# Another order of the second attention part beside the first chunk of token work

**Profiler page.** How to read it: one execution, slowest core, us unless ns; L and a number is a source line. 1 busy time by engine, 2 the same in 40 slices (tenths; PEclk the granted TensorE clock), 3 DMA queues, 4 the chain that set the end, 5 groups by cost and what they waited for, 6 DMA issues and landing times.

```text
span 751.1 us, 13078 instructions
## 1 busy us (share of the span) xinstructions
PE 730.0 (97%) x4852; PEld 637.0 (85%) x4852; DVE 327.6 (44%) x687; ACT 301.1 (40%) x813; POOL 163.8 (22%) x253
## 2 busy tenths in 40 slices
PE   4889999999999999999999999999999999999998
PEld 3658888988888887888898999999899999999997
DVE  6878876777677535725312221312221131213111
ACT  4767867777768666634431111211111111111110
POOL 6798121202122151425760000000000000000000
PEclk9999999999999999999999999999999999999999
DMA  7984455454543310002440102101010210111001
GB/s 136 224 191 75 97 126 119 96 124 109 112 86 103 93 56 28 29 21 88 144 116 11 43 1 43 42 0 26 16 42 0 42 42 0 18 24 43 0 1 42
DMA packets 165458, 48.98 MB, mean 65 GB/s; under 512 B 142496, under 2 KB 159392, under 8 KB 165408
## 3 DMA queue, kind: packets, MB, share of 16 engines
q1 hardware_dynamic: 128704, 43.99, 23.4%
q10 hardware_dynamic: 36704, 4.34, 3.8%
HBM read 34.98 MB, written 9.37 MB: 59 GB/s over the span
## 4 chain that ended last, share of the span: by engine, by line
PE 87%; DVE 4%; DMA 3%; ACT 2%; issue 1%; SPq 1%; POOL 0%; ACTq 0%; DVEq 0%
PE bank L1394 28%; PE bank L1396 27%; PE bank L1395 27%; PE bank L1452 2%; PE bank L1415 2%; DMA probs_dram<-probs_blocks 1%; PE bank L1552 1%; ACT probs L835 1%; DMA probs_t<-probs_dram 1%; PE bank L1564 1%; POOL w_l L729 0%; DVE probs L1149 0%; SPq L532 0%; DVE neg_max L1159 0%; DMA stage<-in_moe_w_ch_dram 0%
## 5 line engine op out<-in xcount | busy, mean ns | idle before, releaser
L1361 DVE SCALAR_TENSOR_TENSOR h_l<-bank,h_h 128x384 fp32r<-128x384 f32 x96 | 53.5, 557 | 289.4 <-ACT h_h L1086 289.3
L1086 ACT ACTIVATE h_h<-bank 128x384 fp32r<-128x384 f32 x96 | 47.2, 491 | 317.7 <-PE bank L1396 317.7
L1396 PE MATMUL bank<-ut_h,w_l 128*128 128x384 f32 x384 | 129.4, 337 | 0.0
L1394 PE MATMUL bank<-ut_h,w_h 128*128 128x384 f32 x384 | 129.3, 337 | 0.0
L1395 PE MATMUL bank<-ut_l,w_h 128*128 128x384 f32 x384 | 128.9, 336 | 0.0
L1396 PE MATMUL bank<-w_h,h_l 128*128 128x512 f32 x288 | 113.7, 395 | 0.0
L1395 PE MATMUL bank<-w_l,h_h 128*128 128x512 f32 x288 | 113.5, 394 | 0.0
L1394 PE MATMUL bank<-w_h,h_h 128*128 128x512 f32 x288 | 112.0, 389 | 0.0
L1394 PE MATMUL bank<-xs_h,wk_h 128*128 128x256 f32 x288 | 83.6, 290 | 0.2
L1395 PE MATMUL bank<-xs_l,wk_h 128*128 128x256 f32 x288 | 81.1, 282 | 0.0
L1396 PE MATMUL bank<-xs_h,wk_l 128*128 128x256 f32 x288 | 81.0, 281 | 0.0
(11 more groups left out here) (122 smaller groups left out, 1152.4 us busy)
## 6 DMA issues: line engine op xcount, KB each, us to landing
stage<-in_moe_w_ch_dram SPq DMA_DIRECT2D x16, 512.0 KB, 3.3
out_dram<-result SPq DMA_DIRECT2D x18, 256.0 KB, 2.0
u_tile<-result SPq DMA_DIRECT2D x80, 48.0 KB, 2.0
probs_dram<-probs_blocks SPq DMA_DIRECT2D x12, 240.0 KB, 2.5
probs_t<-probs_dram SPq DMA_DIRECT2D x36, 80.0 KB, 2.1
k_raw<-in_k_dram ACTq DMA_DIRECT2D x64, 40.0 KB, 2.3
q_raw<-in_q_dram SPq DMA_DIRECT2D x64, 40.0 KB, 2.2
q_raw<-in_q_dram SPq DMA_DIRECT2D x64, 32.0 KB, 2.1
```

What stands on the lines that cost most here:

```text
L1086: act.activation(h_h[:, m % KRING, :], h_bank[m % 2][:, 0:C2], ACT.Relu).then_inc(hh_done, 1)
L1361: dve.scalar_tensor_tensor(h_l[:, m % KRING, :], h_bank[m % 2][:, 0:C2], 0.0, h_h[:, m % KRING, :].bitcast(F32), op0=ALU.max, op1=ALU.subt ...
L1394: pe.matmul(dst, lhs[0], rhs[0], start=start, stop=False)
L1396: return pe.matmul(dst, lhs[1], rhs[0], start=False, stop=stop)
```

**Starting point.**

- time, median of 3 runs: 754.15 us (752.09 to 756.03)
- profiled execution: 752.84 us, span 751.1 us
- TensorE busy: 730.0 us (97%)
- VectorE, ScalarE, GpSimd busy: 327.6, 301.1, 163.8 us
- TensorE busy in 0 to 40 us: 26.50 of 40 us
- in 40 to 70 us: 27.54 of 30 us, mean granted clock 0.94
- in 70 to 120 us: 48.39 of 50 us
- from 120 us on: 627.54 of 631 us
- chain that ended last: TensorE 87%, VectorE 4%, DMA 3%, ScalarE 2%

**Computes.**

```python
def _attn_ref(q, k, v):                      # q, k, v: (4, 8, 576, 64)
    scores = scale * np.matmul(q, k.transpose(0, 1, 3, 2))
    scores = np.where(masks[None, :, :, :], scores, -1000000000.0)
    scores = scores - np.max(scores, axis=-1, keepdims=True)
    attn = np.exp(scores)
    attn = attn / (np.sum(attn, axis=-1, keepdims=True) + 1e-09)
    return np.matmul(attn, v)

def _moe_ref(x, mu_k, mu_r, w_k, w_v, w_r):  # x: (4, 576, 512), d_ff 1024
    x_prev = np.concatenate([np.zeros((B, 1, D)), x[:, :-1, :]], axis=1)
    xk = mu_k * x + (1.0 - mu_k) * x_prev
    xr = mu_r * x + (1.0 - mu_r) * x_prev
    k = np.maximum(xk @ w_k, 0.0)
    v = k * k @ w_v
    r = 1.0 / (1.0 + np.exp(-(xr @ w_r)))
    return r * v

def _moe2_ref(x, U, V, w_ch1, w_ch2):        # rank 32, d_ff 2048
    h = x.transpose(0, 2, 1) @ U @ V
    u = x + h.transpose(0, 2, 1)
    return u + np.maximum(u @ w_ch1, 0.0) @ w_ch2
```

**Modification.** In the order of part 1's attention, on all engines: the block of scores of pair (1,2) is drained by VectorE before the transposes of pair (1,3), the transposes of (1,2) come before the scores of (1,1), and the normalisation of (1,2) comes before the scores of (1,3); TensorE moves its units 2 and 3 each one place ahead and does the values of index 1 before the scores of (1,3). The products D of (1,2) and (1,3) come one slot later. VectorE does the normalisation of (1,3), the transposes A of (2,0) and the copy of D (1,1) ahead of the mix in slot 5. ScalarE loads the exponential's table for chunk 0 after that slot's attention copy. GpSimd makes chunk 1's input for r before the last piece of w_r is split. In SyncE's loop the values that follow the product of p = 1 are loaded 4 slots behind it, where it was 1; this holds for all parts. Some loads of keys move on ScalarE's queue.

```diff
--- before.py
+++ after.py
@@ -99,13 +99,13 @@
 
 LATER = {"A": [-13, -6, -5, -4], "B": [-7, -4, -1, 1], "T": [-5, -2, 0, 4], "D": [-1, 1, 3, 6]}
 THIRD_ONE = dict(LATER, A=[-10, -6, -5, -4])
-FIRST_ONE = {"C": [None, None, 5, 6], "D": [None, 5, 6, 7]}
+FIRST_ONE = {"C": [None, None, 5, 6], "D": [None, 5, 7, 8]}
 SECOND_ONE = {"A": [-5, -4, -3, -1], "B": [-4, -3, -1, 1], "C": [-2, 0, None, None], "T": [None, None, 0, 4], "D": [-1, 1, 3, 6]}
 MOVED_FROM = nth(2, 2)
 KEYS_BY_SCALAR = FIRST_KEYS + [divmod(n, PAIRS) for n in range(MOVED_FROM, NPART * PAIRS)]
 
 Q_BEHIND = [4, 1, 3, 3]
-V_BEHIND = [1, 1, 3, 1]
+V_BEHIND = [1, 4, 3, 1]
 SLOT_OF = {}
 for k in range(1, NPART):
     for p in range(PAIRS):
@@ -130,7 +130,7 @@
 
 def normalised_in(slot):
 
-    return sorted([(k, p) for (st, k, p), n in SLOT_OF.items() if st == "C" and n == slot + 1])
+    return sorted([(k, p) for (st, k, p), n in SLOT_OF.items() if st == "C" and k > 1 and n == slot + 1])
 
 
 LAST_SLOT = max(SLOT_OF.values())
@@ -164,7 +164,7 @@
 UNITS = [("k", 0), ("k", 1), ("k", 2), ("k", 3), ("r", 0), ("r", 1), ("k", 4), ("k", 5), ("k", 6), ("k", 7)]
 
 FIRST_UNITS = 4
-V_AFTER = [[[], [], [], [], [1], [], [], [2, 3], [4], [5, 6, 7]]] + [[[], [], [], [0, 1], [], [2], [], [3], [4], [5, 6, 7]]] * (NC1 - 3)\
+V_AFTER = [[[], [], [], [], [], [], [], [2, 3], [4], [5, 6, 7]]] + [[[], [], [], [0, 1], [], [2], [], [3], [4], [5, 6, 7]]] * (NC1 - 3)\
     + [[[], [], [], [0], [1], [2], [], [3], [4], [5, 6, 7]]] * 2
 assert NUNIT == len(UNITS)
 
@@ -642,7 +642,7 @@
                 ns = [nth(k, p) + buffers for late in sorted(set(later)) for k, p in pairs_in(st, slot - late) if later[p] == late]
                 return [n for n in ns if n < NPART * PAIRS]
 
-            for slot in range(UNIT["r", 1], LAST_SLOT + 4):
+            for slot in range(UNIT["r", 1], LAST_SLOT + 6):
                 for k, p in pairs_in("T", slot):
                     probs_to_dram(k, p)
                 for n in behind("A", slot, RAWS, Q_BEHIND):
@@ -777,9 +777,13 @@
             pool.wait_ge(zeroed, 2)
             for t in range(KT):
                 mix_r(0, t)
-            for n in SPLIT_ORDER[3:]:
+            for n in SPLIT_ORDER[3:-1]:
                 split_both(n)
-            for c in range(1, NC1 - 1):
+            for t in range(KT):
+                mix_r(1, t)
+            split_both(SPLIT_ORDER[-1])
+            low_xr(1)
+            for c in range(2, NC1 - 1):
                 make_xr(c)
 
             wait_drained(pool, LAST_D)
@@ -973,7 +977,7 @@
                         wait(act, unit_mm, c * NUNIT + n + 1)
                         wait(act, x2_done, (c - 1) * T1 + m + 1)
                         act.activation(sig[:, m, :], unit_bank[n % 2][:, :], ACT.Sigmoid).then_inc(unit_out, 1)
-                        if m == T1 - 1 and c < MIX_CHUNK - 1:
+                        if m == T1 - 1 and 0 < c < MIX_CHUNK - 1:
                             act.activation(unused[:, :], zeros[:, :], ACT.Exp)
                     if last and n in (6, 8):
                         split_high(FIRST2 + EARLY2 + (n - 6) // 2)
@@ -983,6 +987,8 @@
                                 attention(*step)
                         else:
                             attention_slot(c * NUNIT + n)
+                            if (c, n) == (0, UNIT["r", T1 - 1]):
+                                act.activation(unused[:, :], zeros[:, :], ACT.Exp)
                         if n == NUNIT - 2 and c > 0:
                             high_x(1, c + 1)
                     else:
@@ -1035,31 +1041,31 @@
             attention("C", 0, 2)
             high_first(0)
             first_shift(1)
-            load_keys(1, 1, range(2, 3))
+            load_keys(1, 1, range(2, 4))
             first_shift(2)
             attention("C", 0, 3)
             high_first(1)
             high_first(2)
-            load_keys(1, 1, range(3, 4))
-            load_keys(1, 2, range(2))
+            load_keys(1, 2, range(1))
             first_shift(3)
             om_for_r(0, 0)
             high_first(3)
-            load_keys(1, 2, range(2, 4))
+            load_keys(1, 2, range(1, 3))
             mu_for_r(0, 0)
             relu(0, 0)
             high_sq(0, 0)
             relu(0, 1)
+            load_keys(1, 2, range(3, 4))
             shift_for_r(0, 1)
             shift_for_r(0, 2)
             shift_for_r(0, 3)
             relu(0, 2)
+            high_sq(0, 1)
             first_exps(1, 0)
-            high_sq(0, 1)
             load_keys(1, 3, range(2))
+            high_sq(0, 2)
             first_exps(1, 1)
             load_keys(1, 3, range(2, 4))
-            high_sq(0, 2)
             relu(0, 3)
             high_sq(0, 3)
             attention("C", 1, 0)
@@ -1271,15 +1277,17 @@
                     for k, p in pairs_in("T", slot + n):
                         normalise(k, p)
                         turn_probs(k, p)
+                    early = [("A", 2, 0), ("D", 1, 1)] if (c, n) == (0, UNIT["r", T1 - 1]) else []
+                    if early:
+                        normalise(1, 3)
+                    for step in early:
+                        attention(*step)
                     for t in range(KT):
                         if not last and n == MIX_SLOT[c][t]:
                             mix(c + 1, t)
-                    soon = slot + n == FIRST_ONE["C"][3] - 1
-                    if soon:
-                        normalise(1, 3)
                     steps = steps_in(slot + n) if c < MIX_CHUNK else []
                     for step in steps:
-                        if step[0] != "D" or n < NUNIT - 1:
+                        if step not in early and (step[0] != "D" or n < NUNIT - 1):
                             attention(*step)
                     if n == NUNIT - 1:
                         square(c, M1 - 1)
@@ -1288,7 +1296,7 @@
                                 attention(*step)
                         if not last:
                             low_xk(c + 1)
-                    if c < MIX_CHUNK and not soon:
+                    if c < MIX_CHUNK:
                         for k, p in normalised_in(slot + n):
                             normalise(k, p)
                     elif c >= MIX_CHUNK:
@@ -1334,23 +1342,24 @@
             mix(0, 1)
             mix(0, 2)
             low_first(1).then_inc(first_low, 1)
+            attention("D", 0, 3)
             low_first(2).then_inc(first_low, 1)
-            attention("D", 0, 3)
             mix(0, 3)
             low_first(3).then_inc(xkl_done, 1)
             attention("A", 1, 0)
             attention("A", 1, 1)
             square(0, 0)
             attention("B", 1, 0)
+            square(0, 1)
+            attention("A", 1, 2)
             attention("B", 1, 1)
-            square(0, 1)
             normalise(1, 0)
-            attention("A", 1, 2)
             normalise(1, 1)
             square(0, 2)
+            attention("B", 1, 2)
             attention("A", 1, 3)
-            attention("B", 1, 2)
             attention("D", 1, 0)
+            normalise(1, 2)
             attention("B", 1, 3)
             for c in range(NC1):
                 chunk(c)
@@ -1594,16 +1603,17 @@
                 first_unit(1, t)
             first_unit(0, KT - 1).then_inc(unit_mm, 1)
             first_unit(1, KT - 1).then_inc(unit_mm, 1)
+            unit(0, 2)
             attention("B", 1, 0)
-            unit(0, 2)
+            unit(0, 3)
             attention("B", 1, 1)
-            unit(0, 3)
             unit(0, FIRST_UNITS)
             attention("C", 1, 0)
             attention("B", 1, 2)
             values(0, 0)
             attention("D", 1, 0)
             attention("C", 1, 1)
+            values(0, 1)
             attention("B", 1, 3)
             for c in range(NC1):
                 chunk(c)
```

**Predicted.** TensorE was taken to bound the kernel, busy for 730.0 of 751.1 us. The terms summed as 754.15 - 1.7 - 1.2 + 1.2 = 752.45 us, with a range of 749.4 to 755.2 us.

**After the run.** Change in run time: +1.8%.

The change makes the kernel slower: 768.84 us (766.94 to 771.13, 4 runs), where the kernel before took 755.09 us (752.09 to 758.85, 4 runs) beside it. The ratio is 1.0181, with a 95% interval of 1.0125 to 1.0236. The profiled execution took 768.34 us, its span is 766.6 us. The profiled execution of the kernel before took 752.84 us, one of its quicker ones, so the two traces lie 15.5 us apart where the medians lie 13.75 us apart.

The account below looks back on a forecast made before the run.

Parts of the forecast that it names:

- strongest way to slower: Load of (2,0)'s values: a 3 us wait plus half clock costs 4.5 instead of 1.2 us, ending at 755.7 us.
- 1.2 us won at pair (2,3): TensorE's 1.20 us wait for (2,3)'s probabilities goes, as value loads ahead of their store move three slots later.
- 1.2 us lost at (2,0): Values of (2,0), loaded behind those of (2,2), need 4.5 us against TensorE's 3.3 us of work: 1.2 us lost.
- The waits of 1.02 and 0.70 us: TensorE idle ahead of (1,1)'s transposes and (1,3)'s scores; both were to shrink to about 0.3 us.
- 1.7 us were forecast to last to unit 7: Part 1's new order on TensorE: shorter waits and (1,3) following about 1.3 us sooner win 1.7 us by unit 7.
- The limit: Unit 6 needs its bank back from the first sigmoid, behind exponentials and a table load starting no earlier; no separate size.
- The sum for r of chunk 1: Chunk 1's sum for r on TensorE: gains nothing, as TensorE has no wait there.

**Why the prediction was wrong.**

Forecast was 752.4 us, no change beyond 0.5%, with a range up to 755.2 us; measured were 768.84 us against 755.09 us, 1.8% above the kernel before. That is beyond even its strongest way to slower, 755.7 us, which itself lay outside its range.

**The main cause is a load behind a store in SyncE's queue.** Pair (k,p) is head pair p of attention part k. A slot is the stretch of one unit of the token layer. The change puts the product of pair (1,2) with its values one slot later. SyncE issues the values of pair (2,1) three slots behind that product, so they slipped from slot 9 to slot 10, where the queue first waits for VectorE to turn the probabilities of pair (2,2), stores them and reads them back. Issued at 85.41 us instead of 63.16, they left TensorE standing for 7.54 us before the product (2,1), and over that wait and the half clock behind it the lag of TensorE behind the kernel before grows from 4.27 to 13.53 us in the traces. With that load alone put back ahead of the store the changed kernel took 758.62 us instead of 768.84; with the two products moved alone, in the kernel before, it took 763.94 us against 755.85. One edit takes 10.2 us away, the other brings 8.1 us in. Of the 13.0 us between the changed kernel and the kernel before as it ran beside these (755.85 us), this load has 10.2, the other value loads have 4.1, and all the rest of the change takes 1.3 off.

**The step that failed** is the list of what the change does to the loads. The prediction followed the number that the diff changes for the loads (1 to 4 slots behind the product of p = 1), found the values of (2,0) behind those of (2,2), and stopped. It used the later slot of product (1,3), but did not carry the later slot of product (1,2) through the rule that ties loads to products, and so the load of (2,1), which costs 9 to 10 us, is no term of its sum; its strongest way to slower was again only the load of (2,0), with a longer wait and the clock at half behind it. That half clock came.

**The value loads four slots behind the product of p = 1** were priced at zero in sum: 1.2 us won at pair (2,3), 1.2 us lost at (2,0). The first came as forecast: the lag falls from 13.53 to 12.27 us there. The second was mis-sized: in the trace it is 1.56 us of wait and 1.57 us of half clock (the lag goes from 2.70 at the product (2,0) to 4.27). And a third was not seen: the same edit puts the values of (3,0) behind the probabilities of (3,0), and that product waits 1.78 us, with 1.5 us of half clock (lag 14.11 to 15.65). With the load of (2,1) put back, these loads back in their places too took the time from 758.62 to 754.53 us: this edit costs 4.1 us.

**The new order on the compute engines** did at first what it was said to do on TensorE. The waits of 1.02 and 0.70 us are gone, the clock is 1.00 from 46 to 47 us where it was 0.50, and TensorE reaches the unit r1 of chunk 0 3.87 us sooner. Of that, 1.7 us were forecast to last to unit 7. In the profiled execution nothing lasted: unit 6 waits 2.99 us for the sigmoid, the clock falls to 0.50, and TensorE goes from 0.71 us ahead at unit 6 to 0.96 us behind at the scores ahead of product (2,0). The limit was named (sigmoid behind exponentials and table load), but its wait was taken as short and its clock as free. With all value loads in their old places, and the rest of the change kept, the kernel took 754.53 us beside 755.85 us before (ratio 0.9979, 0.9963 to 0.9996); there the wait for the sigmoid is 1.71 us, and in its trace TensorE is 0.51 us ahead at the same scores. So the direction is barely shown and the size, 1.3 us for all that is left, is less than forecast; it is a tenth of what the loads cost.

**The sum for r of chunk 1** was said to win nothing, and neither trace shows TensorE waiting for it. No run tried it alone.

The Trainium skill, page "DMA: Bandwidth & Descriptors", section "Anatomy of one DMA — SWDGE (gpsimd) path", says that DMA engines do not wait on semaphores, and that the issuing sequencer does, before it dispatches. The section is written for DMAs that GpSimd issues, the queue here is SyncE's. If the same holds there, one unfulfilled wait holds back all that stands behind it, and the trace agrees: SyncE's queue issues nothing between 71.05 and 80.43 us, while the values of (2,1) needed only the product (1,2), which was over at 60.3 us.

**What to carry to other kernels.**

Where loads are placed relative to compute steps, moving a step moves loads that the diff doesn't show: write out the new order of the issuing queue, entry by entry, for each edited table, and look at what every load now stands behind. Keep a load ahead of a transfer that waits for a late producer, if its own buffer is free before that: here the load's buffer was free at 60.3 us and the load went out at 85.41, behind such a store. In the profile of the change, gaps of 1.56 and 1.78 us on TensorE cost about double, as the clock was at half behind them; with the load of (2,1) put back, a gap of 1.38 us at the first of the two products cost no clock. So price a gap both ways, with and without its clock.

**What the runs showed of the hardware.**

In the profile of the change the granted clock fell to 0.50 behind waits of 1.56 us (product (2,0)) and 1.78 us (product (3,0)), and during a wait of 2.99 us (ahead of unit 6) and one of 7.54 us (product (2,1)); TensorE lost 1.57 and 1.5 us more behind the first two. Ahead of unit 6 it fell to 0.50 behind a wait of 1.71 us with all values in their old places, and stayed at 1.00 behind one of 1.65 us when the keys were loaded later as well. It also stayed at 1.00 behind 1.38 us ahead of product (2,0) with the load of (2,1) put back. Waits of nearly the same length went both ways, and these runs do not say why. The issue of one of the four key loads on ScalarE's queue took 1.85 us in the profile of the change, where it is 0.32 to 0.51 us for its neighbours, and ScalarE began the next table load 1.41 us late.
